# Loading the token columns of a chunked attention in four parts of 32 instead of one of 128

## The chip, the cores and the metric

The kernel runs on one core of a Trainium2 chip. A core has TensorE (PE, matmuls; its weight loads are listed apart as PEld), VectorE (DVE), ScalarE (ACT), GpSimd (POOL) and SyncE (SP, which issues most transfers). Matmul results go to PSUM, eight banks of 128 partitions by 512 float32. The metric is device time in microseconds of one launch; the median of the runs counts.

## The reference, cut to what matters

A gated linear attention (batch 2, 8 heads, 768 steps, head size 40) feeds two feed-forward layers in a row (1536 tokens, width 320, hidden width 2048).

```
for t in range(S):
    m_new = max(f_gate[t] + m, i_gate[t])
    f_stab, i_stab = exp(f_gate[t] + m - m_new), exp(i_gate[t] - m_new)
    C = f_stab * C + i_stab * outer(v[t], k[t])        # state, per batch and head
    n = f_stab * n + i_stab * k[t]
    y[t] = sigmoid(o_gate[t]) * (C @ q[t]) / max(|n . q[t]|, 1)
...
h = x @ w_in;  x = (h - tanh(h)) @ w_out               # first layer
h = x @ w_in;  x = (h * tanh(softplus(h))) @ w_out     # second layer
```

## The kernel before, in words

The 768 steps are cut into six chunks of 128 tokens. For one chunk, the 16 pairs of batch and head (called heads here) are worked in two halves `b` of 8. Within a chunk the recurrence is matrix work: the scores of the chunk's queries and keys (`scores_of`, L1161) are weighted on DVE by the decay between two tokens (`weigh_scores`, L835) and stay in `decay`, 128 source tokens by 128 target tokens for each head. Then, for each half:

- `sum_past` (L1166 to L1176): for each of 4 pairs of heads, `qs` (104 rows by 128 tokens) is the stationary operand and the state of the past (82 columns for two heads) streams; the result goes to the bank `inter`.
- `sum_chunk` (L1178 to L1192), called twice with 4 heads each: for each head, `decay` (128 by 128 tokens) is stationary and `v1`, the values with a column of ones (41 columns), streams; the result goes to the bank `intra`.
- `sum_state` (L1194 to L1202): `kw`, the weighted keys (128 tokens by 40), is stationary and `v1` streams. The output of an even head starts at partition 0 and that of an odd head at partition 64 of the bank `score[b]`.
- On DVE, `mix` (L838) waits for the sums, joins past and chunk, divides, gates and writes `y`; `update_state` (L873) takes in the new state.

All operands here are float32. The trace lists each such matmul of the program twice (two loads and two matmuls): the 96 matmuls of L1190 in the program's run are 192 pairs in it, the 40 of L1175 are 80.

On PE the program order is written out. Chunk 0 runs at the start (L1367 to L1406); there `keep_dense` (L1356) puts a dummy bfloat16 matmul of 512 columns between the pieces, and `sum_past` is left out, since there is no past. After that `steps` (L1339) weaves the feed-forward work of group `g` with the attention of chunk `g + 1`: `in_tile` (matmuls of L1222) and `out_tile` (L1230) alternate, and `attend` (L1276) puts the sums of half 0 at step 2, and those of half 1 with both `sum_state` at step 4. Chunk 1 stands in a first copy of `steps`, in which the weights are still being split on ACT, DVE and POOL; chunks 2 to 4 run in a loop of three passes (L1408); chunk 5 is written out behind it. Then comes the last group of the first layer, without attention, and the second layer (L1475 to L1501).

The feed-forward matmuls wait for other engines by semaphores: `in_tile` for the bank that DVE's `residue` (L900) frees two steps earlier, `out_tile` for `low_part` (L233), which in the first copy of `steps` DVE makes, and in the loop mostly POOL.

Of the kernel before, what the change touches and what calls it, by code (L numbers as in the profile page):

```python
# [14 lines left out]
def build(nc, q_t, k_t, k_tok, v_tok, o_tok, gate_i, gate_f, w_in1, w_out1, w_in2, w_out2, out):  # L15
    CH, _, D, HP, L = q_t.shape
# [4 lines left out]
    BP = HB // 2  # L21
    E = D + 1
# [12 lines left out]
    PU = NP // 2  # L35
    RING = 4
    ORDER = (1, 0, 2, 3)
    LAG = 2
    H_BANKS = 2
    SLOTS = 5  # L40
# [7 lines left out]
    def place(name, shape, dt, offset=None):  # L48
        size = 2 if dt == BF16 else 4
        for n in shape[1:]:  # L50
            size *= n
        size = (size + 31) // 32 * 32
        if offset is None:
            offset = at[0]
            at[0] += size
        return nc.alloc_sbuf_tensor_at(name, shape, dt, offset=offset)
# [29 lines left out]
    decay = place("decay", [P, NH, L], F32)  # L86
    qs = place("qs", [R, HP, L], F32)
    ks = place("ks", [R, HP, L], F32)
    flat = nc.dram_tensor("neg_top_rows", (NH, L), F32).ap()
    v1 = place("v1", [P, NH, E], F32)  # L90
# [3 lines left out]
    state = place("state", [R, HP, 2 * E], F32)  # L94
# [52 lines left out]
    intra, inter = bank[6], bank[7]  # L147
# [349 lines left out]
    def _(act_):  # L497
# [15 lines left out]
        def weights_from_rows(c, q):  # L513

            act_.wait_ge(spread0, NQ * c + ORDER.index(q) + 1)
            if c > 0:
# [228 lines left out]
    def _(dve):  # L745
# [69 lines left out]
        def exponents_of(c, q, turned=None):  # L815
# [3 lines left out]
            if turned is not None:  # L819
                dve.wait_ge(spread0, ORDER.index(q) + 1)  # L820
            elif q % 2 == 0:
# [300 lines left out]
    def _(pe):  # L1122
# [43 lines left out]
        def sum_past(c, b, first):  # L1166

            if b == 0:
                pe.wait_ge(carry_ready, c)
                if not first:  # L1170
                    pe.wait_ge(weighted, NQ * c + 4)
            pe.wait_ge(sums_read, 2 * c + b)
            pe.wait_ge(state_ready, 2 * c - 1 + b)
            for n in range(BP):
                pe.matmul(inter[:, 2 * n * E:2 * (n + 1) * E], qs[:, BP * b + n, :], state[:, BP * b + n, :],  # L1175
                          start=True, stop=True)  # L1176

        def sum_chunk(c, b, part, first):  # L1178

            if part == 0:  # L1180
                pe.wait_ge(weighted, NQ * c + 2 * b + 2)
                pe.wait_ge(v_ones, c + 1)
                if not first:
                    pe.wait_ge(sums_read, 2 * c + b)
                else:
                    pe.wait_ge(weights, 3 + b)
            to = intra0[b] if first else intra
            for n in range(part * QH, (part + 1) * QH):
                h = HB * b + n
                last = pe.matmul(to[:, n * E:(n + 1) * E], decay[:, h, :], v1[:, h, :], start=True, stop=True)  # L1190
            if part == 1:
                last.then_inc(sums, 1)  # L1192

# [53 lines left out]
        def out_tile(g, p, half, first):  # L1247
            if half == 0:
                if p == 0:
                    pe.wait_ge(kept, g + 1)  # L1250
                    if first:
                        pe.wait_ge(weights, 2 * NQ)
                if first:
                    wait_split(pe, p - p % 2 + 1, p % 2)
                wait_low(pe, g, p)
            j = 2 * p + half
            last = project_out(act_hi[:, p % RING, :], act_lo[:, p % RING, :], j, wo1_hi, wo1_lo, j == 0,
                               j == FT - 1)
            if half == 1:
                last.then_inc(outs, 1)  # L1260
# [6 lines left out]
        def spread_rows(c, q):  # L1267

            alone = (c, q) == (0, 0)
            for n in range(QH):  # L1270
                h = QH * q + n
                last = pe.matmul(spread_banks[c][q][:, n * L:(n + 1) * L], pick[:, h:h + 1].to_broadcast([P, P]),  # L1272
                                 top_parts[c][:, :], start=alone, stop=(alone or n == QH - 1))
            last.then_inc(spread0, 1)

        def attend(c, n, k, slot, first):  # L1276
# [15 lines left out]
            if (k, slot) == (2, 3):  # L1292
                if first:
                    scores_of(c, 1, 0, False)
                    scores_of(c, 1, 1, False)
                sum_past(c, 0, first)
                sum_chunk(c, 0, 0, False)
                sum_chunk(c, 0, 1, False)
            if (k, slot) == (4, 3):
                sum_past(c, 1, first)  # L1300
                sum_chunk(c, 1, 0, False)
                sum_chunk(c, 1, 1, False)
                sum_state(c, 0)
                sum_state(c, 1)
# [34 lines left out]
        def steps(g, c, n, first=False):  # L1339
            for k in range(NP + LAG):  # L1340
                if c is None and k == NP:
                    in_of(0, 0, True)
                for half in range(2):
                    if k < NP:
                        in_tile(g, k, half, first)
                    if c is not None:
                        attend(c, n, k, half, first)
                for half in range(2):
                    if k >= LAG:
                        out_tile(g, k - LAG, half, first)  # L1350
                    if c is not None:
                        attend(c, n, k, 2 + half, first)
                if c is None and k == 4:
                    turn_first()
# [21 lines left out]
        pe.wait_ge(c_pool, 6)  # L1376
        for q in ORDER:
            spread_rows(0, q)
# [165 lines left out]
```

## Time and profile before

| | us |
|---|---|
| median of 3 runs | 429.05 |
| the 3 runs | 429.05, 429.01, 439.18 |
| span of the profiled execution | 437.4 |
| PE busy | 432.3 (99%) |
| PEld busy | 412.5 (94%) |
| DVE, ACT, POOL busy | 262.6, 278.0, 163.5 |

The profile is of one execution. Its span, 437.4 us, runs from the first to the last instruction; the page gives no other time for it. Of the three times only 439.18 is longer than that span. In the list of groups, "128*128" behind a matmul's operands is the stationary operand's rows and columns, and "128x41" the streamed one. Matmuls are pipelined: the mean duration of one is longer than the distance from one to the next, and the distance is read from the chain, where "x16" with 1.75 us are 16 matmuls that hold the chain for 1.75 us.

### The profile page before, as it was taken

To read this page: it belongs to the slowest core of one execution; us is meant where nothing else is said; L and a number is where in the kernel's file an instruction comes from. 1 tells how busy PE (TensorE), PEld (TensorE's weight loads), DVE (VectorE), ACT (ScalarE), POOL (GpSimd) and SP (SyncE) were. 2 spreads that over 40 slices of the span, in tenths; PEclk is the share of its full clock that TensorE was granted. 3 is DMA by queue.
4 is the path that set the end of the run, shared out by engine and by line. 5 is a ranking of instruction groups with operands and counts; after the bars stand their busy time and mean duration, and the time that the engine had idled before them with its cause. 6 is when DMAs were issued, how large, how long until landed. Compare 5 with 4: busy or idle time off the path is not lost.

```text
span 437.4 us, 8759 instructions
## 1 busy us (share of the span) xinstructions
PE 432.3 (99%) x3245; PEld 412.5 (94%) x3245; DVE 262.6 (60%) x547; ACT 278.0 (64%) x480; POOL 163.5 (37%) x133
## 2 busy tenths in 40 slices
PE   8999999999999999999999999999999999999997
PEld 5889999999999999999999999999999899988896
DVE  5457797749557774854626555777555644464460
ACT  4549646624642562462236579897887788788892
POOL 4137850422332042223215905554314531444244
PEclk9999999999999999999999999999999999999999
DMA  7856160023016003900033240000000000010001
GB/s 207 264 175 191 49 202 1 26 106 122 0 49 200 0 3 89 280 21 0 1 91 86 90 120 3 1 1 31 1 1 30 2 0 1 0 60 2 1 1 60
DMA packets 14864, 28.14 MB, mean 64 GB/s; under 512 B 1584, under 2 KB 7472, under 8 KB 14832
## 3 DMA queue, kind: packets, MB, share of 16 engines
q1 hardware_dynamic: 14444, 26.72, 20.0%
q10 hardware_dynamic: 388, 0.99, 0.9%
q8 instruction: 20, 0.33, 0.3%
q14 instruction: 12, 0.10, 0.1%
HBM read 25.71 MB, written 2.00 MB: 63 GB/s over the span
## 4 chain that ended last, share of the span: by engine, by line
PE 93%; ACT 2%; issue 2%; POOL 2%; DVE 0%; POOLq 0%; ACTq 0%
PE bank L1222 40%; PE bank L1230 26%; PE bank L1455 9%; PE bank L1190 5%; PE bank L1161 3%; PE bank L1175 2%; PE bank L1359 1%; PE bank L1200 1%; PE bank L1272 1%; POOL act_lo L484 1%; PE bank L1206 1%; PE bank L1431 1%; PE bank L1264 1%; ACT soft L685 1%; PE bank L1137 0%
## 5 line engine op out<-in xcount | busy, mean ns | idle before, releaser
L484 POOL TENSOR_TENSOR act_lo<-hid,act_hi 128x512 fp32r<-128x512 f32 x48 | 65.9, 1404 | 96.2 <-ACT act_hi L700 96.2
L1222 PE MATMUL bank<-x_lo,wi_hi 128*128 128x256 f32 x336 | 90.2, 283 | 0.0
L1230 PE MATMUL bank<-wo_hi,act_hi 128*128 128x320 f32 x256 | 79.9, 312 | 0.0
L1230 PE MATMUL bank<-wo_hi,act_lo 128*128 128x320 f32 x256 | 79.1, 309 | 0.0
L1230 PE MATMUL bank<-wo_lo,act_hi 128*128 128x320 f32 x256 | 79.1, 309 | 0.0
L233 POOL TENSOR_TENSOR act_lo<-act,act_hi 128x512 fp32r<-128x512 f32 x28 | 36.0, 1287 | 114.0 <-ACT act_hi L548 114.0
L1222 PE MATMUL bank<-x_hi,wi_hi 128*128 128x256 f32 x224 | 65.4, 292 | 0.6 <-DVE x_lo L894 0.6
L542 ACT ACTIVATE act<-bank 128x512 f32<-128x512 f32 x48 | 28.7, 597 | 56.1 <-PE bank L1222 53.1
L1222 PEld LDWEIGHTS bank<-x_lo,wi_hi 128*128 128x128 f32 x336 | 64.3, 191 | 0.0
L1222 PE MATMUL bank<-x_hi,wi_lo 128*128 128x256 f32 x224 | 63.4, 283 | 0.0
L900 DVE TENSOR_TENSOR act<-bank,act 128x512 f32<-128x512 f32 x48 | 33.1, 689 | 47.9 <-ACT act L542 47.7
L548 ACT ACTIVATE act_hi<-act 128x512 fp32r<-128x512 f32 x48 | 30.2, 632 | 36.1 <-DVE act L900 36.0
L1230 PEld LDWEIGHTS bank<-wo_hi,act_hi 128*128 128x128 f32 x256 | 48.2, 188 | 0.4 <-issue 0.4
L1230 PEld LDWEIGHTS bank<-wo_lo,act_hi 128*128 128x128 f32 x256 | 48.2, 188 | 0.0
L1230 PEld LDWEIGHTS bank<-wo_hi,act_lo 128*128 128x128 f32 x256 | 48.1, 188 | 0.0
L1063 DVE TENSOR_TENSOR hid<-hid,soft 128x512 f32<-128x512 f32 x48 | 30.0, 686 | 28.1 <-ACT soft L692 28.1
L1055 DVE COPY hid<-bank 128x512 f32<-128x512 f32 x44 | 30.1, 685 | 24.1 <-ACT soft L669 22.2
L1222 PEld LDWEIGHTS bank<-x_hi,wi_hi 128*128 128x128 f32 x224 | 42.8, 191 | 1.5 <-DVE x_lo L894 0.8
L1222 PEld LDWEIGHTS bank<-x_hi,wi_lo 128*128 128x128 f32 x224 | 42.8, 191 | 0.0
L669 ACT ACTIVATE soft<-bank 128x512 f32<-128x512 f32 x48 | 27.1, 596 | 20.8 <-PE bank L1222 20.7
L1455 PE MATMUL bank<-wo_hi,act_hi 128*128 128x320 f32 x128 | 39.9, 312 | 0.2 <-POOL act_lo L484 0.2
L1455 PE MATMUL bank<-wo_hi,act_lo 128*128 128x320 f32 x128 | 39.6, 309 | 0.0
(151 smaller groups left out, 992.9 us busy)
## 6 DMA issues: line engine op xcount, KB each, us to landing
stage<-w_out SPq DMA_DIRECT2D x8, 640.0 KB, 4.7
decay<-neg_top_rows SPq DMA_DIRECT2D x8, 512.0 KB, 3.8
stage<-w_in SPq DMA_DIRECT2D x6, 512.0 KB, 6.7
ks<-k_t SPq DMA_DIRECT2D x12, 160.0 KB
kt<-k_tok SPq DMA_DIRECT2D x6, 320.0 KB, 5.4
out<-out_sb SPq DMA_DIRECT2D x12, 160.0 KB, 1.9
v<-v_tok SPq DMA_DIRECT2D x5, 328.0 KB, 4.6
qs<-q_t SPq DMA_DIRECT2D x10, 160.0 KB
```

The lines of the kernel that those rows point to most:

```text
L233: eng.tensor_tensor(act_lo[:, p % RING, :], act[:, p % RING, :], act_hi[:, p % RING, :], ALU.subtract).then_inc(last_low if p == NP - 1 el ...
L484: pool.tensor_tensor(act2_lo[:, half, p, :], hid[:, p, :], act2_hi[:, half, p, :], ALU.subtract).then_inc(low2, 1)
L542: act_.activation(act[:, p % RING, :], hidden[p % 2][:, :], ACT.Tanh).then_inc(tanh_done, 1)
L548: act_.activation(act_hi[:, p % RING, :], act[:, p % RING, :], ACT.Copy).then_inc(highs, 1)
L669: act_.activation(soft[:, p, :], hidden2[p][:, :], ACT.Exp).then_inc(exps2, 1)
L900: dve.tensor_tensor(act[:, p % RING, :], hidden[p % 2][:, :], act[:, p % RING, :], ALU.subtract).then_inc(residues, 1)
L1055: dve.tensor_copy(hid[:, p, :], hidden2[p][:, :]).then_inc(copied2, 1)
L1063: dve.tensor_tensor(hid[:, p, :], hid[:, p, :], soft[:, p, :], ALU.mult).then_inc(prod2, 1)
L1190: last = pe.matmul(to[:, n * E:(n + 1) * E], decay[:, h, :], v1[:, h, :], start=True, stop=True)
L1222: last = pe.matmul(dst, w, x, start=(n == 0), stop=(n == len(parts) - 1))
L1230: last = pe.matmul(dst[b][:, 0:DM], a[:, t], w[:, j, :], start=(first and n == 0), stop=(last_tile and n == 2))
L1455: last = pe.matmul(wide_acc[b][:, 0:DM], a[:, j % 2, p, t], w[:, f, :], start=(f == 0 and n == 0), stop=(f == FT - 1 and n == 2))
```

## The change

`TOKEN_PARTS` holds four slices of 32 tokens. In `sum_past` and `sum_chunk` one matmul with 128 stationary columns becomes four with 32, which stream the same columns and write partitions 0 to 31, 32 to 63, 64 to 95 and 96 to 127 of the same columns of the same bank. What is computed, the waits and the signals are the same; the signal hangs on the last part of the last head. In the trace one program matmul of these two functions thus becomes eight pairs instead of two.

```diff
+    TOKEN_PARTS = tuple(slice(n, n + L // 4) for n in range(0, L, L // 4))
...
             for n in range(BP):
-                pe.matmul(inter[:, 2 * n * E:2 * (n + 1) * E], qs[:, BP * b + n, :], state[:, BP * b + n, :],
-                          start=True, stop=True)
+                for t in TOKEN_PARTS:
+                    pe.matmul(inter[t, 2 * n * E:2 * (n + 1) * E], qs[:, BP * b + n, t], state[:, BP * b + n, :],
+                              start=True, stop=True)
...
             for n in range(part * QH, (part + 1) * QH):
                 h = HB * b + n
-                last = pe.matmul(to[:, n * E:(n + 1) * E], decay[:, h, :], v1[:, h, :], start=True, stop=True)
+                for t in TOKEN_PARTS:
+                    last = pe.matmul(to[t, n * E:(n + 1) * E], decay[:, h, t], v1[:, h, :], start=True, stop=True)
```

On PE at chunk 0 (the opening) the order before was as follows; a row is a line of the program, the output's shape and how many matmuls stand in a row.

```order
L1161 MATMUL bank<-qs,ks 128x128 x8
L1359 MATMUL bank<-filler 128x512
L1190 MATMUL bank<-v_75,decay 128x41 x4
L1359 MATMUL bank<-filler 128x512
L1190 MATMUL bank<-v_75,decay 128x41 x4
L1359 MATMUL bank<-filler 128x512
L1190 MATMUL bank<-v_75,decay 128x41 x4
L1359 MATMUL bank<-filler 128x512
L1190 MATMUL bank<-v_75,decay 128x41 x4
L1359 MATMUL bank<-filler 128x512
L1200 MATMUL bank<-v_75,kw 40x41 x16
```

The same place with the change (lines are numbered a few higher):

```order
L1162 MATMUL bank<-qs,ks 128x128 x8
L1362 MATMUL bank<-filler 128x512
L1193 MATMUL bank<-v_75,decay 32x41 x16
L1362 MATMUL bank<-filler 128x512
L1193 MATMUL bank<-v_75,decay 32x41 x16
L1362 MATMUL bank<-filler 128x512
L1193 MATMUL bank<-v_75,decay 32x41 x16
L1362 MATMUL bank<-filler 128x512
L1193 MATMUL bank<-v_75,decay 32x41 x16
L1362 MATMUL bank<-filler 128x512
L1203 MATMUL bank<-v_75,kw 40x41 x16
```

Nothing moved; each four matmuls with 128 output partitions are sixteen with 32. Half 0 of chunk 1, between the feed-forward tiles, was

```order
L1230 MATMUL bank<-wo_hi,act_hi 128x320
L1230 MATMUL bank<-wo_lo,act_hi 128x320
L1230 MATMUL bank<-wo_hi,act_lo 128x320
L1161 MATMUL bank<-qs,ks 128x128 x8
L1175 MATMUL bank<-state,qs 128x82 x4
L1190 MATMUL bank<-v_75,decay 128x41 x8
L1222 MATMUL bank<-x_hi,wi_hi 128x256
```

and is now

```order
L1233 MATMUL bank<-wo_hi,act_hi 128x320
L1233 MATMUL bank<-wo_lo,act_hi 128x320
L1233 MATMUL bank<-wo_hi,act_lo 128x320
L1162 MATMUL bank<-qs,ks 128x128 x8
L1177 MATMUL bank<-state,qs 32x82 x16
L1193 MATMUL bank<-v_75,decay 32x41 x32
L1225 MATMUL bank<-x_hi,wi_hi 128x256
```

Again the neighbours stay, and the two sums have four times as many matmuls, each a quarter as wide in its output.

## Rows read from the trace of the kernel before

**Rows 1.** Page: busy time of each engine, share of the span, instructions.

```profile
PE 432.3 (99%) x3245; PEld 412.5 (94%) x3245; DVE 262.6 (60%) x547; ACT 278.0 (64%) x480; POOL 163.5 (37%) x133
```

**Rows 2.** Page: the chain that ended last, share of the span by line.

```profile
PE bank L1222 40%; PE bank L1230 26%; PE bank L1455 9%; PE bank L1190 5%; PE bank L1161 3%; PE bank L1175 2%; PE bank L1359 1%; PE bank L1200 1%; PE bank L1272 1%; POOL act_lo L484 1%; PE bank L1206 1%; PE bank L1431 1%; PE bank L1264 1%; ACT soft L685 1%; PE bank L1137 0%
```

**Rows 3.** Windows: stretch, its length, busy us and instructions by engine, granted clock, DMA.

```profile
15.00:25.00 10.00, 10.00 (x73) 8.93 (x73) 4.75 (x16) 2.29 (x4) 0.97 (x1) 1.00 0.60 174
...
66.00:105.00 39.00, 39.00 (x347) 38.44 (x347) 27.66 (x70) 18.41 (x34) 10.29 (x9) 1.00 0.21 72
105.00:144.00 39.00, 39.00 (x349) 38.65 (x348) 26.13 (x64) 17.98 (x32) 10.32 (x9) 1.00 0.22 70
```

**Rows 4.** Waits of PE: who waited for whom, total us, times, longest.

```profile
PE bank L1359 <- POOL filler L413: 1.0, 1, 1.0
PE bank L1222 <- DVE x_lo L894: 0.6, 1, 0.6
```

**Rows 5.** Chain, first loop pass: start us, us, engine, line, count.

```profile
81.02 0.85 PE bank L1175 x8
81.87 1.75 PE bank L1190 x16
83.63 1.98 PE bank L1222 x16
85.60 1.76 PE bank L1230 x12
87.37 1.92 PE bank L1222 x16
...
93.65 0.74 PE bank L1200 x32
94.40 2.11 PE bank L1222 x16
```

**Rows 6.** Groups by line and shape: count | busy us, mean ns | idle before.

```profile
L1190 PE MATMUL bank<-v,decay 128*128 128x41 f32 x192 | 26.2, 300 | 0.0
L1175 PE MATMUL bank<-state,qs 104*128 104x82 f32 x80 | 10.3, 271 | 0.0
L1200 PE MATMUL bank<-v,kw 128*40 128x41 f32 x192 | 5.4, 216 | 0.0
```

**Rows 7.** Windows of L1200 alone, loop: PE busy (touched), PEld busy (touched), clock.

```profile
93.87:93.96 0.09, 0.09 (x15) 0.09 (x11) 1.00 0.00 0
93.96:94.05 0.09, 0.09 (x16) 0.09 (x12) 1.00 0.00 0
94.05:94.14 0.09, 0.09 (x15) 0.09 (x10) 1.00 0.00 0
```

**Rows 8.** Chain of the opening.

```profile
16.13 1.56 PE bank L1190 x8
...
23.65 0.43 PE bank L1359
24.08 1.25 PE bank L1200 x32
25.33 0.54 PE bank L1359
25.87 0.64 PE bank L1206 x3
```

**Rows 9.** Timeline of PE in the opening: start us, us, engine, line, operation, count.

```profile
23.45 0.63 PE L1359 MATMUL bank<-filler 128*128 128x512 bf16 x1
...
27.45 0.39 PE L1359 MATMUL bank<-filler 128*128 128x512 bf16 x1
```

**Rows 10.** Windows of L1200 alone, opening.

```profile
24.30:24.90 0.60, 0.60 (x25) 0.60 (x22) 1.00 0.00 0
```

**Rows 11.** Timeline of DVE in the opening, with idle time before and releaser.

```profile
23.69 0.17 DVE L852 TENSOR_SCALAR den<-bank 128x8 f32<-128x8 f32 x1 [2.09 <-PE bank L1190]
```

**Rows 12.** Timeline of DVE in the first copy of `steps`.

```profile
42.70 1.30 DVE L233 TENSOR_TENSOR act_lo<-act,act_hi 128x512 fp32r<-128x512 f32 x1
44.22 0.50 DVE L846 TENSOR_TENSOR mixed<-bank,cols 128x328 f32<-128x328 f32 x1 [0.22 <-PE bank L1190]
...
48.99 0.68 DVE L233 TENSOR_TENSOR act_lo<-act,act_hi 128x512 fp32r<-128x512 f32 x1
```

**Rows 13.** Chain of the first copy of `steps`.

```profile
49.84 1.99 PE bank L1230 x12
```

**Rows 14.** Page: DMA queue of instructions: packets, MB, share of 16 engines.

```profile
q8 instruction: 20, 0.33, 0.3%
```

**Rows 15.** DMA queues from 106 to 190 us.

```profile
q1 hardware_dynamic: 2832, 7.00, 29.0%
```

## The prediction

> **What bounds the kernel now.** I read the page's busy times first. PE is busy 432.3 of 437.4 us, every other engine 64% or less [rows 1]. The list of waits says the same from the other side: the longest wait of PE's matmuls after the first filler is 0.6 us [rows 4]. In the loop PE is busy 39.00 of 39.00 us in a pass, DVE some 26 to 28 and ACT 18 [rows 3]. So what PE no longer has to do in the loop comes off the end, until another engine is late. The chain by line shows how much is in reach: L1190 5% and L1175 2% of the span [rows 2], some 30 us; what is not in these two lines the change does not touch.
>
> The chain in order of time gives the pace [rows 5]. L1190 holds it for 1.75 us with 16 pairs of load and matmul, 109 ns a pair; L1175 for 0.85 us with 8, 106 ns. One streams 41 columns and the other 82, and both load 128 stationary columns: **the load sets the pace, not the stream.** L1200 shows what narrower loads in different places of the array cost. It loads 40 columns, of even heads for the outputs from partition 0 and of odd heads for those from partition 64, with all 128 rows. 32 pairs hold the chain for 0.74 us, 23 ns each. Inside that stretch, 90 ns long pieces touch 15 to 16 matmuls [rows 7]. At about 204 ns for one [rows 6], that is a start every (204 + 90) / 15.3 = 19 ns; I use 20. A quarter load alone, at L1190's pace per column, would need 27 ns, and 40 columns 34 ns. A pair every 20 ns is less than one load after another would allow, so the two places load at the same time.
>
> The change asks for four places at once.
>
> **The change part by part.** I call the four parts of one stationary operand a turn; before it was one pair of 106 to 109 ns.
>
> *A turn after.* No row shows four parts. Lower bound: all four load together at the pace of one place. Two pairs of 40 columns take 40 ns in L1200, so 32 columns take 32 ns. Upper bound within this mechanism: pairs never come closer than L1200's 20 ns, 80 ns a turn. I take **45 ns**, nearer the lower end, because L1200 already overlaps the loads of the two places it has and its 20 ns look like its own load, not like a limit on issue; the 13 ns on top are for eight instructions where L1200 has four in about the same time.
>
> *A half of a chunk.* 8 turns of L1175 and 16 of L1190, 0.85 + 1.75 = 2.60 us before [rows 5], become 24 x 0.045 = 1.08 us: 1.52 us less. (0.77 and 1.83 less at 32 ns; 1.92 and 0.68 less at 80.)
>
> *Going into and out of parts.* L1200 pays for that today: 0.74 - 32 x 0.020 = 0.10 us on the way in, and on the way out the 16 matmuls of L1222 behind it take 2.11 us instead of 1.92 [rows 5], 0.19 more. That is 0.29 for a visit, 0.145 each way. Half 0 had no such visit and gets one (0.29). Half 1 enters two functions earlier, and between its 32-column parts and the 40-column pieces of L1200 I put one more change (0.145). A chunk pays 0.435 us.
>
> *Chunks 2 to 5.* 2 x 1.52 - 0.435 = 2.6 us each, 10.4 us. I let all of it reach the end: PE waits for nothing there now [rows 3, 4], and after it DVE would be busy 28 of 36.4 us.
>
> *Chunk 1.* Here cover is thin. `mix` of half 0 starts at 44.22, only 0.22 us after DVE finished its previous operation [rows 12]; it cannot move further forward. Behind it DVE runs `low_part`, which ends at 48.99 + 0.68 = 49.67, and PE's `out_tile` that needs it starts at 49.84 [rows 13]. If PE arrives 1.2 us earlier it waits for that operation. I credit half 0 with 0.3 us and half 1 with 1.52 - 0.145 = 1.4: 1.7 us.
>
> *Chunk 0.* PE is at half pace there. L1190 needs 1.56 us for 8 pairs, 195 ns each [rows 8], and a filler lasts 0.63 us in the records against 0.39 at 27.45 us [rows 9]; the windows nevertheless print a granted clock of 1.00 [rows 3], so here I go by the matmuls and read 1.2 GHz before about 27 us and 2.4 after. L1200 shows the pace of parts at that clock: 25 matmuls touched in 0.60 us [rows 10], of some 270 ns, are one every 35 ns, so a turn lies between 70 x 32/40 = 56 and 140 ns; I take 70. Each of the four pieces of 8 turns goes from 1.56 to 8 x 0.070 + 0.29 = 0.85 us: 0.7 less, 2.8 in all. It reaches the end: the opening's chain runs through these pieces, fillers and L1200 on PE without a break [rows 8], and DVE waited 2.09 us for the second half's sums [rows 11].
>
> *The program's length.* A loop pass grows from 347 pairs [rows 3] by 3 x 48 = 144. Instructions come by DMA, 20 packets in the run [rows 14], and none came between 106 and 190 us, while the loop jumped back twice [rows 15]. If the longer body were fetched again at each jump, 5 packets of 437.4 x 16 x 0.003 / 20 = 1.05 us twice would be at most 10 us. I cost it at nothing, since today's body is kept, and leave it as a risk at the upper end.
>
> The sum is 10.4 + 1.7 + 2.8 = 14.9 us of the profiled 437.4. The median, 429.05, is 2% shorter than that span; scaled by 0.98 the gain is 14.6 us, so **414.4 us**. With 32 ns a turn: 4 x 3.2 + 2.0 + 3.3 = 18.2, 411.2 us. With 80 ns: 4 x 0.93 + 0.8 + 0.6 = 5.1, 424.0 us.
>
> **The rivals.**
>
> *No concurrency, no change.* The parts are fed to the array one after another. With quarter loads back to back a turn is 4 x 27 = 109 ns, a half gains nothing, five chunks lose 0.44 us each on the changes of parts, and the opening loses 4 x 0.29: 3.5 us more, 432.6. If instead each pair has a floor of 25 ns, a turn is 100 ns (140 at the opening's clock), a chunk breaks even, the opening gains 0.6, and the time is 428.6. For it: no row shows more than two places. Against it: L1200's 20 ns a pair [rows 7] is below 25, and below the 34 ns that its own loads would need in line. The Trainium skill (TensorE: Matmul & The Clock Gate, Part 1, "Wait — 56ns, not 53.3ns?") states such a floor, a start-to-start of about 25 ns however few columns stream. By that rule the 428.6 us would come out; this trace has it broken where two places alternate. 15%.
>
> *Slower: a part's load waits for the matmul before it.* Then load and stream add up. A streamed column costs (1.76/12 - 1.92/16) us / 64 = 0.42 ns by L1230 and L1222 [rows 5], so a pair is 27 + 17 = 44 ns with 41 columns and 61 with 82, and turns are 176 and 246 ns. A half goes from 2.60 to 4.78 us, five chunks lose 4.8 each, the opening (turns of 176 x 195/109 = 315 ns) loses 5.0: about 457 us. This mechanism loses from 100 ns a turn, and by over 2% from about 125. Against it: L1190 hides its stream today, and L1200, with the same 128 rows in both places, hides it too [rows 5, 7]. The Trainium skill says in the same page (Part 3, "What overlaps and what doesn't") that weight loads overlap matmuls in flight only when the row group differs, and the four parts share theirs; by that rule these 457 us would come. The row on L1200 speaks against it. 5%.
>
> *Pairs come no faster than L1200's.* 60 to 80 ns a turn, 418 to 424 us. 12%.
>
> *Another engine takes the place.* The gain on PE is there, but in the loop DVE or POOL comes late as in chunk 1 and half of the 10.4 us is lost: about 419.5. Against it: in a loop pass DVE has over 11 us free [rows 3]. 6%.
>
> The forecast, 32 to 60 ns a turn and nearly all of it at the end, has 62%: its own range is 410 to 418.
>
> **How the numbers follow.** The range takes in the forecast, the slower pace and the lost half: up to 424. Down to 408, because the clock may rise earlier in a denser opening, where each microsecond so gained gives half of one. No concurrency and slower, 20%, are left out. A difference under 2% (8.6 us, so 420.5 to 437.6) is about what a measurement of this kernel cannot tell from no change. Faster by more: nearly all of the 62%, half of the slower pace, some of the lost half: 0.71. Slower by more: 0.05. Within 2%: 0.24.
>
> **What the profile of the changed kernel would show.** The chain at L1193 (the old L1190) should hold about 0.7 us for 64 pairs and L1177 about 0.36 us for 32. If L1193 holds 1.3 us or more, the pairs are paced one by one; at 1.75 or more, nothing overlaps. The first L1225 behind half 0 should be about 0.2 us longer than before. A loop pass should take 36.4 us, not 39, with PE still busy throughout; a wait for `act` or `act_lo` on PE there would be the lost half. In chunk 1 an `out_tile` should wait for `low_part` by up to 1 us. Instruction packets between the loop's jumps would show the fetch. The prediction is wrong if a turn is above 60 ns or if the 2.6 us of a chunk come back as waits.

## The result: 424.27 us, a third of the forecast gain

| kernel | median us | runs, us | against before, 95% interval |
|---|---|---|---|
| before | 429.03 | 429.0 to 439.18 | |
| after | 424.27 | 423.14 to 424.77 | 0.9886 [0.9859, 0.9913] |

The change makes the kernel 4.8 us faster, not 14.6. The forecast of 414.4 us missed, and the measured time lies 0.3 us outside the range of 408 to 424. The gain is clear of noise, but it is under 2%, for which the prediction had a chance of 0.24. Some executions of these kernels take 7 to 10 us longer, the profiled one of before, whose opening ran at half pace, among them; the comparisons leave them out, and below before is read from a second profile, of an execution of 429.48 us with a span of 427.7.

The profiled execution of after took 423.14 us, the fastest of its four, with a span of 421.3. Its page has these lines on the engines and on the instruction queue (packets, MB, share of 16 DMA engines):

```profile
PE 410.9 (98%) x4061; PEld 388.8 (92%) x4061; DVE 263.3 (62%) x547; ACT 278.0 (66%) x480; POOL 163.6 (39%) x133
...
q8 instruction: 24, 0.39, 0.4%
```

PE is busy 98% of the span where it was 99% [rows 1], with 816 pairs more, and 24 instruction packets instead of 20 [rows 14]. The chain of the first loop pass of after (start us, us held, engine, line, count; L1177 is the old L1175, L1193 the old L1190, L1225 the old L1222) answers to [rows 5]:

```profile
74.52 0.71 PE bank L1177 x32
75.23 0.61 PE bank L1193 x64
75.84 2.11 PE bank L1225 x16
```

Here the change does what it should. The two sums of a half hold the chain for 1.32 us instead of 2.60, and the L1225 behind them takes 2.11 instead of 1.98. PE stays full there (a window in the loop: stretch, us, busy us and instructions by engine, granted clock, DMA share, GB/s):

```profile
105.00:144.00 39.00, 39.00 (x518) 38.08 (x515) 28.38 (x66) 20.40 (x34) 12.11 (x11) 1.00 0.21 70
```

What is new stands at the head of the list of PE's waits (who waited for what, us, times, longest), the answer to [rows 4]:

```profile
PE bank L1203 <- issue: 3.2, 1, 3.2
PE bank L1233 <- DVE act_lo L234: 1.4, 1, 1.4
PE bank L1362 <- POOL filler L414: 1.0, 1, 1.0
PE bank L1138 <- DVE diag L809: 0.9, 1, 0.9
```

The two waits for DVE, 2.3 us together, lie in chunk 1; the one for `filler` stood in before too. The first line is larger, and no engine is named in it: "issue" is time in which PE waited for nothing that the profile shows. The chain of the opening says where (L1203 is `sum_state`, the old L1200; L1362 the filler):

```profile
11.24 0.44 PE bank L1193 x32
...
14.29 0.54 PE bank L1203 x21
14.84 3.19 issue
18.03 0.43 PE bank L1203 x11
...
23.11 0.98 PE bank L1225 x6
```

The same places in the second profile of before:

```profile
11.69 0.82 PE bank L1190 x8
...
15.82 0.74 PE bank L1200 x32
...
19.71 1.21 PE bank L1222 x8
```

The pieces of the sums did get shorter, 0.44 instead of 0.82 us. But PE stops in the middle of `sum_state`, between two matmuls that wait for nothing, and the first `in_tile` starts at 23.11 instead of 19.71 us. After the pause PE also ran slower (windows of after):

```profile
10.00:14.80 4.80, 4.80 (x170) 3.29 (x169) 4.50 (x15) 4.31 (x8) 1.26 (x1) 1.00 1.04 322
14.80:18.00 3.20, 0.04 (x2) 0.00 (x0) 1.70 (x7) 1.94 (x3) 1.25 (x1) 1.00 1.08 267
18.00:22.00 4.00, 3.97 (x26) 3.29 (x26) 0.56 (x1) 0.82 (x3) 2.31 (x2) 0.57 0.93 281
```

The granted clock is 1.00 before the stop and 0.57 on average in the 4 us behind it, mostly the lower of the two levels (1.2 of 2.4 GHz).

The books of the two spans, 427.7 and 421.3: up to the first `in_tile` +3.40; from there to the loop, chunk 1 in it, -0.15 (41.87 us before, 41.72 after); from the loop to the end, four chunks, -9.65 (366.12 and 356.47). The sum is -6.40; between the medians it is -4.8.

### The profile page after: what moved, and what is told of

Read it like the earlier page. It is cut to its first block, busy times and chain, and to the rows that moved or that the text cites. A ratio compares the mean times of both kernels' runs of the same rounds, so it can differ in the third digit from the quotient of the medians.

```text
span 421.3 us, 10391 instructions
## 1 busy us (share of the span) xinstructions
PE 410.9 (98%) x4061; PEld 388.8 (92%) x4061; DVE 263.3 (62%) x547; ACT 278.0 (66%) x480; POOL 163.6 (39%) x133
## 4 chain that ended last, share of the span: by engine, by line
PE 86%; DVE 4%; issue 4%; ACT 3%; POOL 2%; POOLq 0%; ACTq 0%; DVEq 0%
PE bank L1225 40%; PE bank L1233 25%; PE bank L1458 10%; PE bank L1162 3%; PE bank L1193 2%; PE bank L1177 1%; POOL act_lo L485 1%; PE bank L1203 1%; PE bank L1209 1%; PE bank L1362 1%; DVE den L855 1%; PE bank L1275 1%; DVE act_lo L234 1%; DVE act L901 1%; PE bank L1434 1%
## 5 line engine op out<-in xcount | busy, mean ns | idle before, releaser
L1225 PE MATMUL bank<-x_lo,wi_hi 128*128 128x256 f32 x336 | 90.2, 283 | 0.0
L1225 PE MATMUL bank<-x_hi,wi_hi 128*128 128x256 f32 x224 | 65.5, 292 | 0.5 <-DVE x_lo L895 0.5
L1225 PEld LDWEIGHTS bank<-x_lo,wi_hi 128*128 128x128 f32 x336 | 64.3, 191 | 0.0
L1225 PE MATMUL bank<-x_hi,wi_lo 128*128 128x256 f32 x224 | 63.4, 283 | 0.0
L1225 PEld LDWEIGHTS bank<-x_hi,wi_hi 128*128 128x128 f32 x224 | 42.7, 191 | 1.6 <-DVE x_lo L895 0.6
L1225 PEld LDWEIGHTS bank<-x_hi,wi_lo 128*128 128x128 f32 x224 | 42.9, 191 | 0.0
```

The source lines that it names most:

```text
L1225: last = pe.matmul(dst, w, x, start=(n == 0), stop=(n == len(parts) - 1))
```

## The experiments

**Before, once more.** The unchanged kernel, to see an opening at full pace.

> The kernel before, unchanged, for a second profile: the first one shows the opening at half pace (a filler 0.63 us) and a span of 437.4 us, longer than two of the three times. If that execution was the exception, this one shows a span near 427 us, the fillers of the opening at 0.39 us, the loop passes still at 39.0 us, and the first loop pass starting near 61 us instead of 71.3. If not, it looks like the first and the whole difference between the two kernels has to lie in the loop.

429.48 us; its rows stand above. A loop pass takes 39.01 us (first `in_tile` at 61.58 and 100.59), as in the first profile (71.33 and 110.35), so only the opening of that one was longer.

**Parts in chunks 1 to 5 only.** In `sum_chunk`:

```diff
-                for t in TOKEN_PARTS:
+                for t in ((slice(0, L),) if first else TOKEN_PARTS):
```

> Parts in chunks 1 to 5, chunk 0 with whole loads as before. Theory (the opening gives the gain back: PE runs out of instructions there for 3.2 us and its clock falls after the gap): no gap in the sums of the opening, gain of the loop kept, about 419 to 420 us. Rival (the opening is neutral, the gain is lost to DVE in chunk 1): 424 us as with the full change, PE still waiting for act_lo in chunk 1.

419.36 us (419.12 to 420.01), 0.9773 [0.9759, 0.9786] of before: the opening's parts cost 4.9 us. The pause is gone:

```profile
15.68 0.74 PE bank L1203 x32
16.43 0.32 PE bank L1362
```

The first `in_tile` starts at 19.57 us, and a loop pass takes 36.56 us (first `in_tile` at 61.29, 97.85, 134.40), as the second and third pass of after do within 0.04 us; the first pass of after took 36.73. This version beats both kernels.

**Parts in chunk 0 only**, the counterpart; `sum_past` is whole.

```diff
-                for t in TOKEN_PARTS:
+                for t in (TOKEN_PARTS if first else (slice(0, L),)):
```

> Parts in chunk 0 alone. Theory (instructions run out): a gap of about 3 us with no releaser on PE before about 20 us, and a time 3 to 5 us above the kernel before, 432 to 434 us. Rival (the opening is neutral or gains): 426 to 429 us and no gap.

434.03 us, 1.0112 [1.0097, 1.0128]: 4.8 us slower than before, with the pause in the same place:

```profile
14.90 2.65 issue
17.55 0.43 PE bank L1203 x11
```

**Parts in chunks 2 to 5 only.** Chunks 0 and 1 are whole.

```diff
-        def sum_chunk(c, b, part, first):
+        def sum_chunk(c, b, part, first, whole=False):
...
+                for t in ((slice(0, L),) if first or whole else TOKEN_PARTS):
```

The calls for chunk 1 set `whole`, and its `sum_past` is whole by the test on `first`.

> Parts in chunks 2 to 5 alone; chunks 0 and 1 as before the change. Theory (chunk 1 waits for VectorE, so that shorter sums there only lengthen waits): as the version with parts in chunks 1 to 5, 419.36 us, within 0.4. The prediction's own term for chunk 1 (1.7 us) would give 421.0.

419.31 us (419.28 to 419.57), 0.977 [0.9757, 0.9784]. Parts in chunk 1 are worth nothing that shows. With whole sums PE waits for neither `act_lo` nor `diag` in the first 70 us; with parts it waits 1.4 and 0.9 us. What PE saves in chunk 1 comes back as these waits. They end with work of DVE that the change hardly moves, as `diag` shows (timeline of DVE, first in the second profile of before, then with parts in chunks 1 to 5):

```profile
53.81 0.54 DVE L808 TENSOR_SCALAR diag<-ident,rows 16x16 f32<-16x16 f32 x1
53.56 0.51 DVE L809 TENSOR_SCALAR diag<-ident,rows 16x16 f32<-16x16 f32 x1
```

It ends 34.64 and 34.50 us behind the first `in_tile`, that is 0.14 us sooner with the parts.

**Part by part.** The same parts in another order, all heads on one part's columns before the next part (`sum_past` alike).

```diff
-            for n in range(part * QH, (part + 1) * QH):
+            for t, n in [(t, n) for t in TOKEN_PARTS for n in range(part * QH, (part + 1) * QH)]:
```

> All parts as in the change, but in the order part by part: all heads of tokens 0 to 31, then of 32 to 63, and so on, so that successive pairs load the same place of the array. If the gain of the loop comes from four places that load at the same time, a turn of four pairs costs 4 x 27 = 109 ns again or more, L1193 holds the chain for 1.75 us or more, a loop pass takes 39.4 us or more, and the time is 429 us or more. If it comes from the smaller loads as such, a loop pass stays at 36.7 us and the time at 424 us.

434.86 us (434.53 to 438.83), 1.016 [1.012, 1.02]. A half takes longer than before the change, as the chain of a loop pass shows (the middle is mixed, since some records of both lines interleave):

```profile
73.26 1.42 PE bank L1177 x29
...
74.87 1.35 PE bank L1193 x57
76.23 2.10 PE bank L1225 x16
```

From 73.26 to 76.23 are 2.97 us against 2.60 before and 1.32 in the change's order. So the gain is not in the narrower loads as such: of the two orders, only the one in which the next pair goes to other columns has it. Its opening also stops, at the same matmul, later and for less:

```profile
16.36 0.55 PE bank L1203 x21
16.91 1.06 issue
17.96 0.43 PE bank L1203 x11
```

The stop comes 2.1 us later than in after and ends at almost the same time. That speaks for something that arrives near 18 us and that the twenty-second matmul needs.

**Two parts of 64.**

```diff
-    TOKEN_PARTS = tuple(slice(n, n + L // 4) for n in range(0, L, L // 4))
+    TOKEN_PARTS = tuple(slice(n, n + L // 2) for n in range(0, L, L // 2))
```

> The change with two parts of 64 columns instead of four of 32, in all chunks. Rows so far per turn of sum_chunk: one part of 128 103 to 109 ns, four parts of 32 38 ns, a part of 32 behind one on the same columns 31 ns. Theory (parts on different columns load side by side, and a turn takes what the load of one part takes, 0.8 ns a column, unless the streaming of 41 columns, 31 to 38 ns, takes longer): 52 ns a turn; the 16 turns of a half show 0.80 to 0.90 us in place of 0.61, the passes take 37.2 to 37.6 us; in the opening only 32 more pairs than before and a pause under 1 us; 420.5 to 422. Rival 1 (only the number of pairs on the way matters, not the columns): as with four parts, 38 to 45 ns, passes 36.6, 418 to 419.5. Rival 2 (loads go one after the other whatever their columns): 100 ns a turn, passes 39, 429.

420.56 to 421.41 us, 0.9807 [0.9792, 0.9822]. The chain of a half:

```profile
70.83 0.72 PE bank L1177 x16
71.56 0.91 PE bank L1193 x32
```

A turn of `sum_chunk` takes 0.91 / 16 = 57 ns: between 38 (four parts, 0.61 / 16) and 109 (one). At the pace of the whole load, 109 / 128 = 0.85 ns a column, 64 columns need 54, so the measured 57 says that two loads on different columns run side by side. `sum_past`, with 82 streamed columns, is as fast in two parts as in four (0.72 and 0.71 us). The opening has no pause, and its first `in_tile` starts at 19.00 us.

**`sum_past` whole.** Parts in `sum_chunk` of chunks 1 to 5 alone; against before:

```diff
-                last = pe.matmul(to[:, n * E:(n + 1) * E], decay[:, h, :], v1[:, h, :], start=True, stop=True)
+                for t in ((slice(0, L),) if first else TOKEN_PARTS):
+                    last = pe.matmul(to[t, n * E:(n + 1) * E], decay[:, h, t], v1[:, h, :], start=True, stop=True)
```

> Parts in sum_chunk of chunks 1 to 5 only; sum_past and the whole opening as before the change. sum_past's 8 turns took 0.85 us before and 0.71 us in parts. Theory (each half gives back those 0.14 us): eight halves by 0.14 or 1.1 us more than 419.36: 420.2 to 420.7, passes 36.9 us instead of 36.56. Rival (the 0.14 us is only the way in and out, which sum_chunk then pays): 419.2 to 419.6.

421.87 us (421.5 to 422.01), 0.9823 [0.9809, 0.9836]: 2.5 us more than with the past in parts too (419.36); I expected 1.1. The chain shows where it goes (lines are one lower):

```profile
71.29 0.85 PE bank L1176 x8
72.14 0.75 PE bank L1192 x64
```

The first function in parts pays the way in: `sum_chunk` takes 0.75 us where it takes 0.61 behind a past in parts. A half so loses 0.14 us in `sum_past` and 0.14 in `sum_chunk`, and the eight halves of chunks 2 to 5 2.2 us. The way in is 0.14 us, so a turn of `sum_past` is (0.71 - 0.14) / 8 = 71 ns.

**Why does PE stop?** Theory: its instructions run out. They come in 16 KB packets on a DMA queue (0.39 MB / 24). In after, the first of them started at 15.28 us, while the weights kept the DMA engines full, and ended at 16.63; the queues in that window of after:

```profile
q1 hardware_dynamic: 184, 0.33, 102.5%
q8 instruction: 1, 0.02, 6.0%
```

and from 16.7 to 18.0 us q1 alone. The rival is that the cut sums themselves leave something behind that stops PE. Five runs put extra instructions or less traffic into the opening; the extra ones are pairs of a 32-column load and a 4-column matmul on the filler:

```diff
+        def tiny_pairs(count):
+            for i in range(count):
+                t = slice(32 * (i % 4), 32 * (i % 4) + 32)
+                pe.matmul(hidden[0][t, 0:4], filler[:, t], filler[:, 0:4], start=True, stop=True)
```

**96 tiny pairs late**, with the opening's sums whole: `tiny_pairs(24)` ahead of each of the four pieces.

> The version with the parts in chunks 1 to 5 only (419.36 us, no pause in the opening), plus 96 pairs of a load of 32 columns and a matmul of 4 that nobody reads, 24 ahead of each of the four sum_chunk pieces of the opening. No stationary columns of the opening's sums are cut; TensorE only gets as many more instructions there as the cut gave it. Theory (TensorE runs out of instructions): it stops at the same place as with the cut, after 21 of the 32 matmuls of sum_state, and goes on near 18.0 us; it gets there some 2 us later than the cut version (14.84 us), so the pause is 1 to 1.5 us instead of 3.19; the first in_tile comes at 21 to 21.8 us instead of 19.57, and the run takes 421 to 422. Rival (the cut sums themselves make the pause, by what their parts leave behind in the array or the banks): no pause, the opening is later only by the pairs themselves, 96 by some 7 to 15 ns or 0.7 to 1.4 us; 420.0 to 420.8.

424.19 to 425.45 us, 0.9884 [0.9866, 0.9903], which is neither theory's picture: no pause, yet some 5 us lost. The granted clock fell:

```profile
10.00:14.00 4.00, 4.00 (x83) 3.32 (x83) 3.05 (x9) 2.86 (x7) 1.26 (x1) 0.99 1.07 267
14.00:18.00 4.00, 4.00 (x63) 3.08 (x61) 1.71 (x6) 3.47 (x4) 0.00 (x0) 0.50 1.09 296
```

PE fell to the lower level at 14 us (from 18 to 22 us it is 0.50 too) and came to `sum_state` at 19.58 us, after the packet, which ended at 16.98. So this run doesn't tell the theories apart.

**96 tiny pairs early**, sums whole: `tiny_pairs(96)` behind the first six fillers.

> As tiny_late, but the 96 pairs stand all together right behind the first six fillers, near 3.7 us, far ahead of the sums. Theory A (the next block of instructions is asked for when TensorE enters the one before, and is long under way beside the weights): the asking moves forward with the instructions, and there is no pause or one under 0.3 us; the run is later than 419.36 by the pairs alone, 0.5 to 1.4 us: 419.9 to 420.8. Theory B (the block comes at a time of its own, near 18 us, whatever was asked when): TensorE stops after 21 of the 32 sum_state matmuls, as in tiny_late, for 1 to 1.5 us, and the run takes 421 to 422. Rival (the cut sums themselves): no pause, as theory A; tiny_late tells these two apart.

419.58 and 419.77 us. No pause; its first packet started at 7.14 us. More instructions alone, far ahead, do no harm, and the packet comes earlier when PE runs through more of them early. That excludes a packet with a time of its own, not the rival.

**Less traffic.** The change as it is, with two weight pieces asked for later on SP:

```diff
-        load_weights(sp, 2)
         loads_qk(1, True)
-        load_weights(sp, 3)
         loads_tok(1)
+        load_weights(sp, 2)
+        load_weights(sp, 3)
```

> The change as it is, with the parts in the opening too, but weight pieces 2 and 3 (0.77 and 0.64 MB) are asked for behind the token tensors of chunk 1 instead of at 8.4 and 13.2 us, so the DMA engines have some 1.4 MB less ahead of 18 us. Theory (the block of instructions is late because it stands behind the weights): TensorE still stops after 21 of 32, but goes on earlier, at 15 to 16.5 us, a pause of 0.3 to 1.7 us instead of 3.19; the first in_tile by 20 to 21.5 us instead of 23.11. The time would be 421 to 422.5 if the weights still come in time for pairs 2 and 3, more if they don't. Rival (the block takes that long whatever else moves): pause 2.9 to 3.4 us and first in_tile near 23, 424 or more.

424.1 us, 0.9884 [0.9868, 0.99]. The pause is 1.81 us instead of 3.19, in the same place (chain, then the window of the pause):

```profile
14.41 0.54 PE bank L1203 x21
14.95 1.81 issue
16.76 0.44 PE bank L1203 x11
```

```profile
14.90:16.80 1.90, 0.09 (x6) 0.04 (x2) 1.73 (x7) 1.84 (x4) 0.00 (x0) 1.00 0.51 183
```

The packet came at 14.28 to 15.37 us, while q1 took 70.6% of the DMA engines where it took 102.5% in after; in the pause the whole share is 51% against 108%. The pause is a little longer than the 0.3 to 1.7 us that I expected, and each kernel has one profile: with all the traffic, the three that stop at this matmul and come to it near 15 us pause 2.65 to 3.19 us. The gain goes again: the clock still fell to 0.64 on average until 21.6 us, and PE waited 1.7 us for the weights that now came late.

**Moving the place.** The change with `tiny_pairs(54)` and with `tiny_pairs(128)` behind the first six fillers. If PE stops at a fixed number of instructions, 54 pairs move the stop 54 pairs forward in the program. And if a packet holds 128 pairs (16 KB), 128 more put every end of a packet back where it was.

> The change as it is (parts in all chunks), plus 54 pairs of a 32-column load and a matmul of 4 columns that nobody reads, right behind the first six fillers near 3.7 us. They move the place in the program at which TensorE stopped in the change (after 21 of 32 sum_state matmuls) 54 pairs forward, into the third of the four cut pieces, and the asking for that block with it, from near 11.3 us to before 8 us. Theory (a pause comes where TensorE reaches the end of a block of instructions before the packet that it asked for on entering that block has landed): the packet lands some 3 us earlier than in the change (16.6 us), no pause over 0.3 us anywhere in the opening, first in_tile at 18 to 19 us instead of 23.11; if the clock also stays at its upper level, 417.5 to 418.5 us, under 419.36. Rival 1 (the cut sums themselves make the pause): pause near 3 us as in the change, 423.5 to 425. Rival 2 (short pairs packed closely drop the granted clock with no pause, as in the run with 24 tiny pairs ahead of each piece): no pause, but half clock from about 14 to 20 us, 421 to 424.

> As shift54 with 128 tiny pairs instead of 54, which is as many instructions as lie between two asked packets, so every place where a block ends is again where it was in the program of the change. Theory of blocks: the pause is back, 2.5 to 3.5 us after 21 of the 32 sum_state matmuls, and ends 1.4 us after the end of a 16 KB packet, as in the four kernels with a pause so far (1.39 to 1.51 us); 423.5 to 425.5 us. Rival (tiny pairs early help in another way, or more instructions early always bring the packet forward): no pause, 418 to 419 us.

With 54 the stop moved to the first pairs of the fourth piece of `sum_chunk` (I had named the third):

```profile
13.53 0.15 PE bank L1193
13.68 2.15 issue
15.83 0.51 PE bank L1193 x31
```

With 128 it is back after 21 of `sum_state`:

```profile
14.54 0.54 PE bank L1203 x21
15.09 2.85 issue
17.93 0.43 PE bank L1203 x11
```

And the instructions counted up to the stop (PE and PEld, behind their busy times; window from 0) are, of after, of 54 and of 128:

```profile
0.00:14.84 14.84, 13.69 (x219) 8.27 (x220) 11.13 (x43) 9.89 (x22) 5.89 (x21) 1.00 0.79 242
```

```profile
0.00:13.67 13.67, 12.57 (x220) 7.81 (x221) 10.04 (x40) 9.06 (x21) 5.89 (x21) 1.00 0.78 234
```

```profile
0.00:15.08 15.08, 14.08 (x347) 9.31 (x348) 11.13 (x43) 10.12 (x22) 5.90 (x21) 1.00 0.80 246
```

The same number within a pair, and 128 pairs more. What stands at the stop, `sum_chunk` or `sum_state`, makes no difference; the count does. The kernels without a stop fit too: they come to the same count later, behind their packet. In the second profile of before PE starts its 220th matmul at 27.1 us, and the first packet ended at 19.61; with whole sums in the opening it is 27.0 and 19.20 us, with two parts 23.4 and 16.34, with 96 tiny pairs late 20.2 and 16.98. No run, though, shows a stop with the opening's sums whole. The end of the pause follows the packet in all six kernels that have one:

| kernel | packet ends, us | PE goes on | later by |
|---|---|---|---|
| after | 16.63 | 18.03 | 1.40 |
| chunk 0 only | 16.04 | 17.55 | 1.51 |
| part by part | 16.47 | 17.96 | 1.49 |
| less traffic | 15.37 | 16.76 | 1.39 |
| 54 pairs | 14.50 | 15.83 | 1.33 |
| 128 pairs | 16.55 | 17.93 | 1.38 |

I missed with 54 all the same: I expected no pause over 0.3 us, and it was 2.15. The place moved forward in the program, but PE also got there 1.2 us sooner (13.68 against 14.84), and the packet ended only 2.1 us earlier than in after. The time is 422.6 us (419.1 to 424.68), 0.9838 [0.98, 0.9875]; with 128 pairs 424.15, 0.9887 [0.9869, 0.9904].

## Why the prediction was wrong, point by point

- **A turn: right, and 4 ns too short.** 45 ns forecast; 16 turns of 38 and 8 of 71 ns are 49 on average. Part of that is luck, for two errors offset each other: `sum_chunk` held 0.61 us where about 0.7 was forecast, `sum_past` 0.71 where it was 0.36. I had given the 82 streamed columns of `sum_past` no price of their own.
- **Into and out of parts: right.** 0.145 each way; the way in measured 0.14 us, and the longer L1225 behind half 0 (2.11 for 1.98) is 0.13 for the way out.
- **Chunks 2 to 5: right.** 2.6 us each, 10.2 in all after scaling; a pass went from 39.01 to 36.56, 2.45 us, with a whole opening (in after to 36.73, 36.57 and 36.60), and the four chunks gave 9.81 us there and 9.65 in after. PE waited for no other engine in these passes; why the first of after is 0.17 us longer stays open. The scaling by 0.98 had no ground: a pass takes 39.0 us in both profiles of before, and only the opening of the first was longer.
- **Chunk 1: wrong, 1.7 us against 0.15 in the books of the spans.** I had seen the thin cover, but for half 0 only. The prediction credited half 1 in full. PE's time came back as waits of 1.4 us for `act_lo` and 0.9 for `diag`, and DVE finishes `diag` only 0.14 us sooner with the parts.
- **Chunk 0: this step failed.** "Each of the four pieces of 8 turns goes from 1.56 to 8 x 0.070 + 0.29 = 0.85 us: 0.7 less, 2.8 in all. It reaches the end". The size was that of an opening at half pace [rows 8]; at full pace a piece went from 0.82 to 0.44 and the filler behind it from 0.22 to 0.32, some 0.28 less, 1.1 us in all. And it did not reach the end: PE got to the end of its instructions before the next packet had landed, paused 3.19 us and ran part of the way to the first `in_tile` at the lower clock. With the parts taken out there the kernel is 4.9 us faster. The lower bound of the range, 408 us, counted on a clock that rises earlier in a denser opening; in the second profile of before the granted clock is 1.00 from 10 to 20 us as it is, and in after it fell.
- **The program's length: the price that would have caught it.** I costed instructions only where the loop jumps back, and there the zero held: in after one packet started at 95.15 us and the next at 181.75, and in between the loop jumped back twice. The straight code of the opening I did not look at, and of the two signs of being wrong that the prediction named, a turn above 60 ns and the gain of a chunk come back as waits, neither came up. What could have been seen: 96 more pairs ahead of a point in the program, run at 14 ns each (0.44 us for 32) while the DMA engines are full.
- **The rivals.** The rows of L1200 decided rightly [rows 5, 7]: four pairs in 38 ns leave neither 100 ns a turn (no concurrency) nor 176 (load behind matmul), nor 60 to 80 (pairs no faster than L1200's). `sum_past` with 71 ns lies in that range, but in two parts as in four, so no floor for a pair sets it. That 424.27 us is near the 424.0 of the sum with 80 ns a turn is chance. The two rules of the Trainium skill that stood beside them (TensorE: Matmul & The Clock Gate, Part 1, "Wait — 56ns, not 53.3ns?", and Part 3, "What overlaps and what doesn't") do not hold for parts on different columns here, where a pair comes every 9.5 ns (0.61 us for 64).

The Trainium skill has a rule that bears on the pause (Runtime: NRT & Kernel Launch, "Instruction fetch mechanics"): the sequencer fetches the next 16 KiB of instructions, 256 of them, while it executes the current ones, and the cost of crossing is "mostly hidden". The runs agree with the first half, since 128 pairs put the stop back in its place. With the second they agree in before and behind the opening, where PE's list of waits has no such line, but not in this opening, where it cost 3.19 us.

What stays open is the clock. It fell after pauses of 3.19 us (after), 1.81 (less traffic), 2.65 (chunk 0 only) and 2.85 (128 pairs), not after 1.06 (part by part) nor in the profiled run with 2.15 (54 pairs), and it fell with no pause at all in the run with 24 tiny pairs ahead of each piece. So the pause is not its only cause, and how much of the 4.9 us the clock takes differs from run to run. In the profiled execution of after I put it at 1.7 us: from `sum_state`'s twenty-first matmul to the first `in_tile`, without the pause, 5.08 us against 3.40 with a whole opening (there the twenty-first taken as 21/32 of its 0.74 us in). Open is also when exactly a packet is asked for.

## What to carry to other kernels

When a change multiplies the number of instructions, price it in straight code under heavy transfers, not only in loops: look for the instruction queue in the DMA view, and for "issue" between two matmuls that wait for nothing. Cut stationary operands by columns where the loads set the pace and the clock and transfers are steady, go round the parts, and, if the profile shows such a pause in the opening, leave the opening whole. Before a term is taken from a profiled execution that is slower than the median, look in which stage it is slower.

## What the runs showed of the hardware

- Four loads of 32 columns on different columns of the array, with their matmuls of 41 float32 columns, take 38 ns together; two of 64 take 57, one of 128 takes 109. By the prediction's estimate of 0.42 ns a streamed column [rows 5], four times 41 columns in line would take 69 ns, so the matmuls overlap as well as the loads. One after another on the same columns, a part's pair takes about 30 ns (0.97 us for 32 in the opening of the run part by part).
- With 82 streamed columns a turn takes 71 ns, in four parts as in two.
- TensorE's instructions arrive 16 KB at a time, and in six kernels it went on 1.33 to 1.51 us after the end of the packet that it lacked, while that end moved from 14.50 to 16.63 us. A loop body of 491 pairs (347 and 144 more) was not fetched again when the loop jumped back.
- Twenty-four very short pairs ahead of each piece of the opening were followed by a clock of 0.50 although PE shows no idle time.
